# Last-stage weights loaded with two pieces under way at a time

### What does this kernel compute?

```python
def _moe_ref(x, w_gate, w_noise, noise, w1, w2):
    ...                                   # top2 experts a token, weights top2_w
    for e in range(E):                    # E = 8, N = 3072, D = 384, F = 1024
        for k in range(2):
            mask = top2[:, k] == e
            h = np.maximum(x[mask] @ w1[e], 0.0)
            out[mask] += top2_w[mask, k, None] * (h @ w2[e])

def _moe2_ref(x, w_gate, w_val, w_out, rms_g):   # w_gate, w_val: 384 x 1536, w_out: 1536 x 384
    rms = np.sqrt(np.mean(x * x, axis=-1, keepdims=True) + 1e-06)
    xn = x / rms * rms_g
    g = xn @ w_gate
    silu = g * (1.0 / (1.0 + np.exp(-g)))
    return (silu * (xn @ w_val) @ w_out).astype(np.float32)
```

### Which lines change?

The three loads of last-stage weights are issued by a new helper. Pieces alternate between two semaphores; the first two are issued at once, and each later one when the piece two before it has landed. Sizes, order of the three loads, splits and all other transfers are the same.

```diff
             def landed3(n):
 
-                return landed1(E - 1) + 16 * PIECES3 * n
+                return landed1(E - 1) + 16 * PIECES3 // 2 * n
+
+            def in_turns(to, fr, n):
+
+                for p in range(PIECES3):
+                    s = (s_stage1, s_stage2)[p % 2]
+                    if p >= 2:
+                        pool.wait_ge(s, landed3(n) + 16 * (p // 2))
+                    c = slice(p * PIECE, (p + 1) * PIECE)
+                    pool.dma_start(to[:, c], fr[:, c]).then_inc(s, 16)
+                pool.wait_ge(s_stage1, landed3(n + 1))
+                pool.wait_ge(s_stage2, landed3(n + 1))
...
             pool.wait_ge(s_we, 2 * E)
-            in_pieces(stage3, w_gate2, s_stage1, landed3(0))
-            pool.wait_ge(s_stage1, landed3(1))
+            in_turns(stage3, w_gate2, 0)
             split(gateH[:], gateL[:], stage3[:], s_last)
             pool.wait_ge(s_last, 1)
-            in_pieces(stage3, w_val2, s_stage1, landed3(1))
-            pool.wait_ge(s_stage1, landed3(2))
+            in_turns(stage3, w_val2, 1)
             done = pool.value_load(ends_i[0:1, E - 2:E - 1], min_val=1, max_val=SLOTS + 1)
             wait_alone(pool, s_g2, done)
             split(valH[:], valL[:], stage3[:], s_last)
             pool.wait_ge(s_last, 2)
-            in_pieces(stage3, w_out2, s_stage1, landed3(2))
-            pool.wait_ge(s_stage1, landed3(3))
+            in_turns(stage3, w_out2, 2)
             for high, c in ((outHa, slice(0, OUT_A * DM)), (outHb, slice(OUT_A * DM, F2C * DM))):
                 split(high[:], outL[:, c], stage3[:, c], s_last)
```

### Where does the old version spend its time?

The page is one execution under the profiler, slowest core; times in us unless marked ns, Lnnn a source line. Parts: engine busy times, 40 slices in busy tenths (PEclk is TensorE's granted clock), DMA queues, the critical chain, the costliest instruction groups (busy, mean ns, idle before and its releaser), DMA issues.

```text
span 1270.6 us, 26415 instructions
## 1 busy us (share of the span) xinstructions
PE 1200.3 (94%) x8577; PEld 1109.0 (87%) x8578; DVE 685.8 (54%) x1274; ACT 491.0 (39%) x1033; POOL 473.8 (37%) x425
## 2 busy tenths in 40 slices
PE   4999999999999999999999992899999999999997
PEld 4777887878879999999999992899999999999997
DVE  7888898886334444444444440444454444444433
ACT  3656666655224333333333341333232323232321
POOL 8368787654625526254364256201010101010000
PEclk9999999999999999999999996899999999999999
DMA  6234433255377787878877862101010101010000
GB/s 221 84 93 130 135 115 115 85 184 212 84 235 212 236 227 233 249 214 242 240 223 233 241 200 76 51 25 56 1 57 19 38 19 38 19 37 19 0 20 19
DMA packets 96177, 156.89 MB, mean 123 GB/s; under 512 B 37728, under 2 KB 71776, under 8 KB 95584
## 3 DMA queue, kind: packets, MB, share of 16 engines
q1 hardware_dynamic: 84384, 107.81, 27.2%
q0 software_dynamic: 11712, 47.98, 12.8%
HBM read 103.52 MB, written 52.23 MB: 123 GB/s over the span
## 4 chain that ended last, share of the span: by engine, by line
PE 46%; POOL 20%; issue 14%; DMA 13%; DVE 4%; ACT 2%; POOLq 0%; DVEq 0%; SPq 0%; ACTq 0%
PE pD L1989 12%; PE pA L1989 12%; PE pA L2003 8%; DMA stage<-w 7%; POOL we L755 6%; PE pA L1694 5%; PE pS L2003 4%; POOL we L753 3%; DMA stage<-w_val 2%; DMA stage<-w_gate 2%; DMA stage<-w_out 2%; POOL stage L764 1%; POOL qk L650 1%; DVE W L1188 1%; POOL fT L631 1%
## 5 line engine op out<-in xcount | busy, mean ns | idle before, releaser
L1883 PE MATMUL pD<-we,xsH 128*128 x612 | 189.5, 391 | 0.0
L1630 DVE TENSOR_TENSOR gs<-pD,sig 128x384 f32<-128x384 f32 x96 | 53.5, 558 | 192.1 <-ACT sig L1121 192.1
L840 POOL DMA_INDIRECT pair<-y_sorted,y_row x48 | 46.1, 961 | 287.6 <-DVE z L1610 271.9
L1694 PE MATMUL pA<-W 64*128 64x128 f32 (+3 forms) x1920 | 137.7, 284 | 14.9 <-DVE W L1188 12.1
L1694 PEld LDWEIGHTS pA<-W 64*128 64x128 f32 (+3 forms) x1920 | 113.7, 172 | 33.9 <-DVE W L1188 17.2
L1883 PEld LDWEIGHTS pD<-we,xsH 128*128 128x128 f32 x612 | 114.1, 188 | 22.1 <-issue 0.2
L1121 ACT ACTIVATE sig<-pD 128x384 f32<-128x384 f32 x96 | 47.2, 491 | 204.1 <-PE pA L1989 204.0
L1912 PE MATMUL pA<-we,hidH 128*128 (+1 forms) x464 | 118.7, 336 | 1.8 <-issue 1.0
L1883 PE MATMUL pD<-we,xsL 128*128 x306 | 120.0, 392 | 0.0
L1188 DVE TENSOR_TENSOR W<-W,prods 128x512 f32<-128x512 f32 (+1 forms) x120 | 101.4, 851 | 23.8 <-PE pA L1694 21.9
L1368 DVE STREAM_TRANSPOSE pA<-hidP 128x512 f32<-128x512 f32 x98 | 64.6, 705 | 84.5 <-DMA hidP<-hid_rows 84.4
(11 more groups left out here) (262 smaller groups left out, 2731.4 us busy)
## 6 DMA issues: line engine op xcount, KB each, us to landing
hid_rows<-hid SPq DMA_DIRECT2D x49, 512.0 KB, 3.0
hidP<-hid_rows SPq DMA_DIRECT2D x196, 128.0 KB, 3.3
stage<-w POOLq DMA_DIRECT2D x48, 384.0 KB, 4.1
qk<-qk_t SPq DMA_DIRECT2D x24, 512.0 KB, 3.7
y_sorted<-yo SPq DMA_DIRECT2D x55, 192.0 KB, 3.5
xs<-x_sorted SPq DMA_DIRECT2D x200, 48.0 KB, 2.1
fT<-f_t SPq DMA_DIRECT2D x12, 512.0 KB, 4.1
vN<-v_n SPq DMA_DIRECT2D x24, 256.0 KB, 2.7
```

The source lines that it names most:

```text
L1630: dve.tensor_tensor(gs[:], pD[:, f % 2 * 512:f % 2 * 512 + TT], sig[f % 2][:], ALU.mult).then_inc(s_u, 1)
L1694: ins = pe.matmul(pA[par][keys, s, c * P:(c + 1) * P], both[r, 1, c, keys], both[r, 0, c], start=True, stop=True)
L1883: ins = pe.matmul(hidden_bank(t, h), (xsL if a else xsH)[t.par][:, k * P:(k + 1) * P], we[:, bass.ds(at + (b * WE + k * F + h * HF), HF)], ...
```

### How fast was the old version?

| | |
|---|---|
| time, median of 3 runs | 1277.01 us (1275.15 to 1278.94) |
| time of the profiled execution | 1272.26 us, span 1270.6 us |
| PE (TensorE matmul) busy | 1200.3 us, 94% |
| DVE, ACT, POOL busy | 685.8, 491.0, 473.8 us |
| DMA under GpSimd's queue (q0) | 47.98 MB, 12.8% of the 16 engines' span |

### What was predicted before the run?

At the passage to the last stage everything was taken to wait for GpSimd, still loading and splitting output weights. 1277.0 less 12.4 for earlier gathers plus about 0.5 for slower landings gave 1265 us, between 1261 and 1271.

### Faster or slower?

New time over old: 0.9892, so faster.

| | before | after |
|---|---|---|
| median | 1276.09 us (4 runs, 1275.15 to 1278.94) | 1263.11 us (4 runs, 1260.51 to 1264.50) |
| ratio | | 0.9892, 95% interval 0.9869 to 0.9916 |
| profiled execution | 1272.26 us, span 1270.6 us | 1260.51 us, span 1258.8 us |

The account below looks back on a forecast made before the run.

Parts of the forecast that it names:

- A load of 25 us shrinks to 16 to 20: GpSimd's three last-stage weight loads: a second piece fills over 2 us latency per piece, saving 15 to 27 us in all.
- Not all counts; the gathers need the last store, so at most 12.4 us: Passage to the last stage: last store lands at 772.2, so the first gather moves from 784.92 to about 772.5.
- Everything behind the gathers moves along unchanged: After the first gather: gathers, norm, transposes and last stage shift earlier with it, at most 12.4 us, otherwise unchanged.
- About 0.5 us for slower landings: Term added to the forecast time: transfers landing more slowly cost about 0.5 us.
- The strongest way to the other side: Before the passage: delayed rows stall TensorE 2 to 3 us in some six tiles, up to 1283 us; slower given 0.03.
- The sum, 1277.0 - 12.4 + 0.5: Whole kernel: 1277.0 us less 12.4 for the earlier first gather, plus about 0.5 for slower landings, gives 1265 us.

### Why was the prediction right?

**The cause of the gain is that GpSimd finishes its tensor work (the splitting of the weights) before the last expert result has been stored, instead of 13 us after.** Before, the first gather of the last stage's input went out 15.8 us behind the last expert result, because GpSimd was still loading and splitting output weights; after the change, 2.6 us behind it. TensorE's gap between the stages, counted from the last expert result, fell from 30.87 to 17.73 us, by 13.1 us, and the medians fell from 1276.1 to 1263.1, by 13.0 us. The forecast was 1265.

- *A load of 25 us shrinks to 16 to 20, because over 2 us of each 384 KB piece's 3.9 us are latency that a second piece fills.* Right: 17.3, 18.9 and 18.2 us, 23.8 us saved over the three. The reading that mattered was a landing time of 3.9 us beside 1.5 us in which the 16 engines worked on the piece. A limit of it appeared: with pieces half as large and two under way the load took 26.9 us, for each half piece also took 4.0 us to land. An estimate fits: about 2.4 us of a landing (3.9 - 1.5) do not go with the size, and halving the pieces pays them twice as often with still only two at a time. A half piece alone was not run, so this is not shown.
- *Not all counts; the gathers need the last store, so at most 12.4 us.* Right in kind, and shown from several sides; the size was 13.0 us (784.92 to 771.90), a little over the stated limit, as the stores landed in 1.9 us instead of 2.6 with no weights on their way beside them. With the output load alone made faster the first gather came 9.9 us behind the last result and the time fell by 0.6%; with the gate and value loads alone the gap was already 17.7 us, as with all three; with all six pieces at once GpSimd idled for 33.8 us and the gap was no shorter (18.0).
- *Everything behind the gathers moves along unchanged.* Right for this kernel, but for a reason that the prediction didn't see. With the gathers moved ahead of the output weights' split and the loads as slow as before, the time stayed at 1273.8 us against 1274.6; with the same order and fast loads it was 1274.4 against 1275.3, the whole gain lost. Four of DVE's operations on the last stage's input, 2.1 us in all by themselves, took 15.4 us beside GpSimd's split; one of them, a scaling of 0.42 us, took 6.62 beside a GpSimd subtraction of 6.85. With the split put off until the input was made, the scaling took 0.42 us again. So GpSimd has to be through with its tensor work, not only to issue early, and faster loads give just that.
- *About 0.5 us for slower landings.* Too small. TensorE's last 15 expert tiles, which it computes while the last-stage weights come in, took 116.0 to 117.1 us in five traces with 384 KB under way, and 118.6 to 121.3 in six with two whole pieces for all three loads (mean 119.9), 3 us more; with six pieces under way 126.1. The strongest way to the other side, that fuller DMA engines delay the expert stage's rows until TensorE stalls for 12 to 18 us, was therefore real in kind: with six under way rows took 7.9 us to land instead of 2.7, and TensorE waited for them. At two under way the price was 3 us.
- *The sum, 1277.0 - 12.4 + 0.5.* Its closeness to the measured time is in part luck, since the loss was 3 us and not 0.5. From the two traces, the gap gives 13.1 us, the last 15 tiles take back 2.5, and the last stage itself 1.2, because 18 of its first products ran at the half clock instead of 10 (0.32 us apart instead of 0.18). That leaves 9.4 us; the spans differ by 11.8. The other 2.4 lie ahead of the last 15 tiles, where the code is the same and where the traces of all kernels scatter by 4.5 us. The medians show 13 to 14 in the two groups of runs; where the 3 to 4 us beyond the terms come from stays open. Part of them may be scatter of single traces: the profiled execution before was 3.8 us under its median, the one after 2.6 under its own. The kernel with half pieces leaves a like amount open: its gap was 33.8 us, longer than the 30.9 before, and its median was still 4.6 us under that of the kernel before.

### What carries over to other kernels?

Where a queue loads piece after piece and waits for each, compare the time of a piece to land with the time in which the DMA engines work on it: the difference is what a second piece can fill. Keep each piece whole, since halving the pieces gave all of it back here. Then find the next thing that the freed engine must wait for; it caps the gain, and more transfers under way than the cap needs only slow the others (9 us on TensorE with six). Before reordering GpSimd's queue, look at which DVE operations read and write SBUF alone in that stretch: here they did not end before the GpSimd tensor operation beside them.

### What did the runs show of the hardware that was not expected?

- A DVE operation from SBUF to SBUF of 0.42 us took 6.62 us beside one GpSimd operation of 6.85 us, and a subtraction of two SBUF inputs 2.35 to 3.60 us instead of 0.56. In the expert stage, where DVE's operations beside GpSimd's splits have an operand in PSUM, none was drawn out: in the trace before, from 640 to 768 us, the 32 subtractions that make `hidL` took 0.68 to 0.69 us each and the 14 that make `xsL` 0.56, with splits running and without.
- Two transfers of 192 KB under way took 4.0 us each to land under the traffic of the expert stage, one of 384 KB alone 3.9. The Trainium skill, "DMA: Bandwidth & Descriptors", section "Anatomy of one DMA — SWDGE (gpsimd) path", gives about 2.0 us plus the bytes at 436 GB/s for a GpSimd-issued transfer. An estimate by it is 2.9 us for a whole and 2.45 us for half a piece; under this load the trace agrees with neither.
- TensorE's granted clock was 0.50 from 776 us to the end of the gap, in the traces before and after and in that of the changed kernel run again, and its first 384-column products behind the gap took 0.52 us instead of 0.34: 10 of them in the trace before and 18 in the one after. The last stage's length follows their number: 470.4 to 470.6 us with 8 to 10, 470.9 with 12, 471.5 to 471.8 with 16 to 18, and 469.1 to 469.2 us where fillers in the gap held the clock at 1.00.
